# Attention values in six pieces of three key blocks a pair, instead of eight pieces of two and three

**Trace summary.** The page is one execution under the profiler, slowest core; times in us unless marked ns, Lnnn a source line. Parts: engine busy times, 40 slices in busy tenths (PEclk is TensorE's granted clock), DMA queues, the critical chain, the costliest instruction groups (busy, mean ns, idle before and its releaser), DMA issues. The chain is left out here.

```text
span 891.8 us, 15630 instructions
## 1 busy us (share of the span) xinstructions
PE 861.2 (97%) x5888; PEld 678.8 (76%) x5888; DVE 436.8 (49%) x496; ACT 360.1 (40%) x671; POOL 297.0 (33%) x208
## 2 busy tenths in 40 slices
PE   4789999999999999999999999999999999999998
PEld 3566666766666766666657999999999999899997
DVE  5867877777877777878516213212212212212111
ACT  4656666666666666666414421111111111111110
POOL 3675775555775555770037520000000000000000
PEclk9999999999999999999999999999999999999999
DMA  5898888898888898985658000000000000001001
GB/s 203 221 240 223 221 221 210 239 257 219 230 210 223 233 252 226 228 218 136 154 169 285 1 1 36 1 1 36 1 1 35 0 0 35 0 0 35 1 0 36
DMA packets 47746, 112.31 MB, mean 126 GB/s; under 512 B 10336, under 2 KB 14432, under 8 KB 47712
## 3 DMA queue, kind: packets, MB, share of 16 engines
q1 hardware_dynamic: 34464, 73.30, 30.9%
q10 hardware_dynamic: 13248, 38.54, 15.8%
HBM read 50.46 MB, written 4.72 MB: 62 GB/s over the span
## 5 line engine op out<-in xcount | busy, mean ns | idle before, releaser
L540 DVE TENSOR_REDUCE neg_max<-trio 128x1 f32<-128x1152 f32 x144 | 194.3, 1349 | 70.5 <-PE trio L310 70.2
L854 DVE SCALAR_TENSOR_TENSOR hT<-trio,hT 128x384 fp32r<-128x384 f32 x96 | 53.6, 558 | 274.4 <-ACT hT L798 274.4
L431 ACT ACTIVATE probs<-trio,neg_max 128x1152 f32<-128x1152 f32 x144 | 175.4, 1218 | 20.3 <-DVE stage L550 12.4
L711 PE MATMUL trio<-w_hi,hT 128*128 128x512 f32 x576 | 179.1, 392 | 0.0
L798 ACT ACTIVATE hT<-trio 128x384 fp32r<-128x384 f32 x96 | 47.2, 491 | 306.3 <-PE trio L700 306.3
L349 PE MATMUL solo<-pT,v_keysA 128*64 128x256 f32 x576 | 160.9, 391 | 2.7 <-DMA pT<-stage 2.7
L349 PE MATMUL solo<-pT,v_keysB 128*64 128x256 f32 x576 | 160.9, 391 | 0.0
L550 DVE STREAM_TRANSPOSE stage<-probs 128x768 f32<-128x768 f32 x144 | 139.3, 968 | 25.1 <-DMA pT<-stage 24.9
L700 PE MATMUL trio<-uT_hi,w_hi 128*128 128x384 f32 x384 | 131.0, 341 | 0.0
L700 PE MATMUL trio<-uT_lo,w_hi 128*128 128x384 f32 x384 | 129.4, 337 | 0.0
L700 PE MATMUL trio<-uT_hi,w_lo 128*128 128x384 f32 x384 | 128.8, 335 | 0.0
(11 more groups left out here) (84 smaller groups left out, 1301.9 us busy)
## 6 DMA issues: line engine op xcount, KB each, us to landing
pT<-stage SPq DMA_DIRECT2D x256, 120.0 KB, 3.3
pT<-stage SPq DMA_DIRECT2D x256, 96.0 KB, 5.1
w_raw<-in_moe_w_ch_dram SPq DMA_DIRECT2D x16, 512.0 KB, 9.7
q_rawA<-in_q_dram ACTq DMA_DIRECT2D x14, 576.0 KB, 6.3
q_rawB<-in_q_dram ACTq DMA_DIRECT2D x14, 576.0 KB, 7.2
k_rawA<-in_k_dram ACTq DMA_DIRECT2D x16, 384.0 KB, 7.3
k_rawB<-in_k_dram ACTq DMA_DIRECT2D x16, 384.0 KB, 7.2
v_keysA<-in_v_dram ACTq DMA_DIRECT2D x16, 288.0 KB, 3.8
```

The costliest lines, as they stand in the source:

```text
L431: nc.scalar.activation(probs[(p + t) % 2][:, :].rearrange("p (c n) -> p c n", c=3), score_banks(p, t), ACT.Exp, bias=neg_max[:, t:t + 1], ...
L540: nc.vector.tensor_reduce(neg_max[:, t:t + 1], score_banks(p, t), XY, ALU.max, negate=True).then_inc(max_ready, 1)
L711: mm = pe.matmul(ps_acc[:, n, :], hT[:, a, f % 2, n * P:(n + 1) * P], w2[b][:, f, :], start=(f == 0 and e == 0), stop=(f == NF - 1 and e = ...
L854: nc.vector.scalar_tensor_tensor(out=hT[:, 1, f % 2, :], in0=ps_h[:, f % 2, 0:C3], scalar=0.0, in1=hT[:, 0, f % 2, :].bitcast(F32), op0=AL ...
```

**Timings so far.**

- median time: 896.99 us
- the profiled execution's own time: 893.62 us
- its span: 891.8 us
- TensorE matmuls busy: 861.2 us (97%)
- VectorE busy: 436.8 us (49%)
- ScalarE busy: 360.1 us (40%)
- from 60 to 270 us: TensorE, VectorE, ScalarE busy: 207.35, 161.97, 138.48 us of 210
- granted TensorE clock from 60 us on: 1.00

**Computes.**

```python
q_pool = q.reshape(B, H, S // 2, 2, D).mean(axis=3)
scores = scale * q_pool @ k.transpose(0, 1, 3, 2)
attn = softmax(scores)                      # over 1152 keys
x = (attn @ v) laid out as (B, 576, 512)
u = x + (x.transpose(0, 2, 1) @ U @ V).transpose(0, 2, 1)
out = u + relu(u @ w_ch1) @ w_ch2
```

**Patch.** The eight pieces of values a pair become six, each of three key blocks: steps 0, 1 and 3 for the first half, 4, 5 and 7 for the second. Steps 2 and 6 hold no values. The last pair, whose values stand after the loop, has the same key blocks in the same order, with the arguments written out.

```diff
-            VALUES_AT = {0: (0, 6, 9), 1: (0, 0, 2), 2: (0, 2, 4), 3: (0, 4, 6),
-                         4: (1, 6, 9), 5: (1, 0, 2), 6: (1, 2, 4), 7: (1, 4, 6)}
+            VALUES_AT = {0: (0, 6, 9), 1: (0, 0, 3), 3: (0, 3, 6), 4: (1, 6, 9), 5: (1, 0, 3), 7: (1, 3, 6)}
...
-                values(*last, *VALUES_AT[0])
+                values(*last, 0, 6, 9)
                 for t in range(0, 2):
                     mix_low(pe, 0, t)
-                for step in range(1, 4):
-                    values(*last, *VALUES_AT[step])
+                values(*last, 0, 0, 6)
                 for t in range(2, 4):
                     mix_low(pe, 0, t)
-                values(*last, *VALUES_AT[4])
+                values(*last, 1, 6, 9)
                 for t in range(4, NQT):
                     mix_low(pe, 0, t)
-                for step in range(5, 8):
-                    values(*last, *VALUES_AT[step])
+                values(*last, 1, 0, 6)
```

**Outcome.** Run time went up by 2.0%.

The changed kernel takes 913.69 us, the median of 4 runs (913.41 to 918.21), against 896.48 us for the kernel before in the same comparison: a ratio of 1.0198, 95% interval 1.0162 to 1.0235, so it is slower by about 17 us. In the two profiled executions the loop over the pairs, from the first turning to the last, grew from 423.45 to 444.77 us, by 21.3.

What follows compares the result with a forecast made beforehand. TensorE's work and ScalarE's loop (copy, exponentials, turning) were taken as nearly balanced, so step lengths count. Losses of 1.2 to 1.5 us a pair over 15 pairs, 18 to 22 us on 897, led to 917 us, range 906 to 922.

Steps and rivals of the forecast that it cites:

- The sum: All steps and the last pair's values: 1.2 to 1.5 us lost a pair, over 15 pairs 18 to 22 us, on 897.
- The growing steps: Steps 5 and 7 grow by 0.55 us each, steps 1 and 3 by 0.42 each less 0.1 of waiting.
- The emptied steps: Steps 2 and 6, without values: step 2 gives back at most 0.1 us, step 6 about 0.2; TensorE idles about 1.
- A floor of 2.6 us: Shortest step without values, from one turning through copy and exponentials to the next: 2.6 us, whatever TensorE does.
- Behind the loop: The last pair's values, after the loop over the pairs, were to cost the same as before.
- The other side: Steps 2 and 6 shrink towards 1.7 us, fewer switches save 0.1 to 0.2 each: 893; within 0.5% 0.09, faster 0.06.

**Why the prediction was right.**

The main cause is that the two steps left without values, 2 and 6, do not get short. Their length is set by a loop through ScalarE: it copies a tile's turned probabilities out of PSUM, then takes the next tile's exponentials, and TensorE can turn the next tile only after those. The four neighbouring steps, in which TensorE is the limit, grow by the matmuls that they took over, less the little waiting that two of them held, while the emptied steps give back next to nothing. Per pair that is 1.64 us (28.15 against 26.51). With the first half of the values alone regrouped, the loss was 0.70 us a pair and the kernel took 901.97 us, so each emptied step costs by itself. With 1 us of extra matmuls put into each emptied step, those steps stayed at 2.70 and 2.62 us; with the copy placed behind the next exponentials, so that the loop is cut, they fell to 1.89 and 1.55, and six pieces then took 27.33 us a pair against 27.30 for eight.

- **The time.** 917 us was forecast, slower, with a range of 906 to 922; it is 913.69. The sum's own 18 to 22 us on 897 would give 915 to 919, so the median lies in the range but just below the sum; no term of the prediction gives the range's ends.
- **The growing steps.** Steps 5 and 7 were to grow by 0.55 us each and did by 0.54. Steps 1 and 3 were to grow by a key block of 0.42 less the 0.1 of waiting that they held, and grew by 0.34 and 0.35.
- **The emptied steps.** A floor of 2.6 us was read from one pass through copy, exponentials and turning; the steps stand at 2.71 and 2.63. Step 2 gave back nothing and step 6 0.16 us, where at most 0.1 and about 0.2 were forecast. TensorE's idle of about 1 us was 1.08 and 0.99 where the trace after was read.
- **The sum.** The forecast loss of 1.2 to 1.5 us a pair was slightly low against 1.64; its own terms add up to 1.4 to 1.5, and the 1.2 has no term. The 18 to 22 us in all hold the 21.3 by which the loop over the pairs grew in the profiled executions, but partly by luck, since two things that the forecast did not have nearly cancel in the first two pairs: the kernel before waited 3.0 us in pair 1 for the DMAs that move turned blocks, and pair 0, which holds no values, took 23.55 us after the change against 21.52, as its turnings took 0.90 us each up to 32.83 us and not only up to 21.14 (0.55 afterwards), with a granted clock of 1.00 in both. Together these pairs took 51.2 us before and 50.7 after; pairs 2 to 15 grew by 21.8 us, 1.55 each. The medians are only 17.2 apart; lowest against lowest of all runs, 913.41 and 893.1, it is 20.3. Why the kernel before spreads over 8 us in its executions, and why pair 0 ran slower, stays open.
- **Behind the loop.** The last pair was to cost the same there, and its stretch is 21.00 us with the old code and, at a full granted clock, with the new.
- **The other side.** The prediction's way to a time no slower, emptied steps shrinking towards 1.7 us, did not happen in this kernel, but came with the copy placed behind the next exponentials: 1.89 and 1.55. It would have needed ScalarE to run ahead of the turning, and its program order forbids that: the exponentials stand behind a copy that waits for TensorE. Even with the copy moved the six pieces took 903.50 us and not the 893 forecast for that case, as step 0 grew by 1.05 us.

The Trainium skill's page "TensorE: Matmul & The Clock Gate" states in its section on the array's architectural detail that ScalarE and VectorE work through their queues strictly in order. The runs agree: swapping two instructions in ScalarE's order, with the same work, took the emptied steps from 2.71 and 2.63 us to 1.89 and 1.55. The Trainium skill's page "Perfetto Trace Analysis", section "Identifying the Most-Contended Engine", advises judging TensorE's headroom otherwise than by its occupancy. That holds here: from 60 to 430 us the kernel before shows 365.90 of 370 us busy, and yet steps 1 and 3, at 2.65 and 2.64 us, held about 0.1 us of waiting each, as the same steps at 2.57 and 2.56 us with the loop cut show.

**What to carry to other kernels.**

Before evening out or merging pieces of work on a nearly full engine, work out for each step the shortest time that the other engines' loop allows; work taken out of a step that already stands at that floor gives nothing back, and work added to a step in which the full engine is the limit costs its full length, less what the step held of waiting. A floor can be found by following one item once around: here turning, copy, exponentials, turning. If such a loop exists only through an in-order engine's program order, swapping two instructions can cut it, but look at who else waits for the one that was put back.

**What the runs showed that was not expected.**

Cutting the loop did not make the kernel faster: with eight pieces it took 905.84 us against 895.64, because the output's half tile in step 0 waited for the delayed copy and the step grew from 3.58 to 4.65 us, more than the 0.28 that steps 1 to 8 gained together (from 22.93 to 22.65). In the profiled executions with the loop cut the stretch from the last turning to the last pair's normalisation took 22.6 us as well, against 21.00; there their granted clock had a mean of 0.66 (six pieces) and 0.78 (eight) from 450 to 455 us, where the kernel before had 1.00. With the loop cut, a piece fewer saved a little in the second half, where steps 5 to 7 sum to 9.13 us with two pieces and 9.26 with three, but not in the first, where steps 1 to 3 sum to 7.89 and 7.70: there the emptied step still waited 0.27 us for ScalarE's copy.
